# Attention and two MLPs on one core: three score buffers for four, and buffers of routing data given free at another point

### Which function is being tuned?

```python
scores = scale * np.matmul(q, k.transpose(0, 1, 3, 2))
scores = np.where(mask, scores + bias[None], -1000000000.0)   # 0 <= i - j < 128, slope by head
attn = softmax(scores); x = np.matmul(attn, v)                # (2304, 512)
r = np.maximum(x @ w_in, 0.0); x = (s * (r * r) + b) @ w_out
noisy_logits = x @ w_gate + np.log1p(np.exp(x @ w_noise)) * noise
top2 = np.argpartition(-noisy_logits, 2, axis=1)[:, :2]       # top2_w: softmax of the two
for e in range(E):
    for k in range(2):
        mask = top2[:, k] == e
        h = np.maximum(x[mask] @ w1[e], 0.0)
        out[mask] += top2_w[mask, k, None] * (h @ w2[e])
```

### What was edited?

The ring of score buffers `x_sc` has three places in place of four, so that `add_bias(i)` waits for the transposes of unit i - 3. The remainders of the first two weight chunks are taken one beat earlier in the head. In an expert's tile `meta_used` is no longer raised when the indices are done but by the instruction that writes `out_to`. In a block the routing data is no longer copied to a tile of its own (`carried_1`): the indices are worked out from `rows_1` itself, and `b_meta_used` is raised by the instruction that writes `out_to_1`.

```diff
-XS = 4
+XS = 3
...
-        carried_1 = sb("carried_1", [P, 1, RW - DM], F32)
...
                 for i in range(LEAD):
                     head_beat(i)
-                    if LEAD - 2 <= i < LEAD:
-                        rest_of_weights(i - (LEAD - 2), i - (LEAD - 2))
+                    if LEAD - 3 <= i < LEAD - 1:
+                        rest_of_weights(i - (LEAD - 3), i - (LEAD - 3))
...
                             dve.sem_inc(meta_ready, 1)
-                            dve.sem_inc(meta_used, 1)
                         if c == 4:
                             dve.wait_ge(out_done, e * (BLK2 * 16))
-                            dve.tensor_scalar(out_to[:], sought[:, 1, :], NOWHERE, None, ALU.add)
+                            dve.tensor_scalar(out_to[:], sought[:, 1, :], NOWHERE, None, ALU.add
+                                              ).then_inc(meta_used, 1)
...
                 def single(e, i):
                     dve.wait_ge(b_rows_in, i * 16 + 16)
-                    dve.tensor_copy(carried_1[:], rows_1[:, :, DM:RW]).then_inc(b_meta_used, 1)
-                    dve.wait_ge(b_meta_used, i + 1)
-                    indices(b_meta, i, carried_1[:], 1, start_f[:, bass.ds(i, 1)], y_from_1[:])
+                    indices(b_meta, i, rows_1[:, :, DM:RW], 1, start_f[:, bass.ds(i, 1)], y_from_1[:])
                     dve.sem_inc(b_meta_ready, 1)
...
                     dve.wait_ge(b_out_done, i * 16)
-                    dve.tensor_scalar(out_to_1[:], sought[:, 1, 0:1], NOWHERE, None, ALU.add)
+                    dve.tensor_scalar(out_to_1[:], sought[:, 1, 0:1], NOWHERE, None, ALU.add).then_inc(b_meta_used, 1)
```

### What did one profiled run look like?

How to read it: one execution, slowest core, us unless ns; L and a number is a source line. 1 busy time by engine, 2 the same in 40 slices (tenths; PEclk the granted TensorE clock), 3 DMA queues, 4 the chain that set the end, 5 groups by cost and what they waited for, 6 DMA issues and landing times.

```text
span 1135.1 us, 18418 instructions
## 1 busy us (share of the span) xinstructions
PE 1055.2 (93%) x5845; PEld 922.1 (81%) x5846; DVE 663.5 (58%) x1984; ACT 480.4 (42%) x988; POOL 126.6 (11%) x130
## 2 busy tenths in 40 slices
PE   5699799999999999999992999999999999999996
PEld 4588699888889888988972979897978879789794
DVE  6777575867766676664556545454545535436422
ACT  6666464556556555444441423232423323223211
POOL 0000000110020020020022121112121121111211
PEclk9799899999999999999995999999999999999999
DMA  6479942343342242132353424252522524323312
GB/s 184 138 230 335 343 158 84 105 135 91 103 140 87 81 154 78 58 113 75 112 170 128 158 75 153 90 183 68 179 96 75 177 91 151 127 81 127 106 46 92
DMA packets 80146, 146.96 MB, mean 129 GB/s; under 512 B 12748, under 2 KB 13388, under 8 KB 80080
## 3 DMA queue, kind: packets, MB, share of 16 engines
q1 hardware_dynamic: 70640, 125.91, 35.0%
q0 software_dynamic: 9440, 20.22, 5.0%
HBM read 109.31 MB, written 47.57 MB: 138 GB/s over the span
## 4 chain that ended last, share of the span: by engine, by line
PE 75%; DVE 6%; issue 5%; DMA 4%; SPq 4%; ACT 4%; POOL 1%; DVEq 0%; ACTq 0%; POOLq 0%
PE bank L1211 21%; PE bank L1213 21%; PE bank L1212 21%; PE bank L1192 3%; DMA rows<-rows_scratch 2%; PE bank L1179 2%; DMA stage_a<-in_w_second 2%; PE bank L1237 1%; PE bank L1158 1%; PE bank L1323 1%; DVE x_sc L789 1%; PE bank L1159 1%; PE bank L1330 1%; ACT x_sc L584 1%; SPq L365 1%
## 5 line engine op out<-in xcount | busy, mean ns | idle before, releaser
L1211 PE MATMUL bank<-w_hi,g_hi 128*128 128x512 f32 x312 | 127.8, 410 | 1.3 <-DVE g_lo L1111 0.7
L1213 PE MATMUL bank<-w_hi,g_lo 128*128 128x512 f32 x312 | 122.6, 393 | 0.0
L1212 PE MATMUL bank<-w_lo,g_hi 128*128 128x512 f32 x312 | 121.7, 390 | 0.0
L644 ACT ACTIVATE relu<-bank 128x384 f32<-128x384 f32 x96 | 47.1, 491 | 163.8 <-PE bank L1213 156.4
L844 DVE SCALAR_TENSOR_TENSOR relu<-relu,sb_scale 128x384 f32<-128x384 f32 x96 | 59.2, 617 | 69.4 <-ACT relu L644 68.4
L740 ACT ACTIVATE g_hi<-bank 128x384 fp32r<-128x384 f32 x64 | 31.5, 491 | 159.4 <-PE bank L1213 159.4
L507 POOL DMA_INDIRECT rows_scratch<-x,slot x36 | 38.8, 1077 | 530.6 <-DVE x L925 521.5
L1077 DVE SCALAR_TENSOR_TENSOR g_lo<-bank,g_hi 128x384 fp32r<-128x384 f32 x64 | 35.5, 555 | 82.4 <-ACT g_hi L740 75.9
L838 DVE TENSOR_TENSOR w_now_lo<-stage_a,w_now_hi 128x1024 fp32r<-128x1024 f32 x48 | 58.7, 1223 | 31.7 <-ACT w_now_hi L638 29.1
L584 ACT ACTIVATE x_sc<-x_sc,least 128x256 f32<-128x256 f32 (+1 forms) x144 | 69.8, 487 | 15.8 <-DVE least L789 15.6
L789 DVE CUSTOM_DVE_ANT_0 x_sc<-bank,nbias 128x256 f32<-128x256 f32 (+1 forms) x144 | 52.8, 404 | 30.9 <-PE bank L1159 22.5
(11 more groups left out here) (208 smaller groups left out, 2799.4 us busy)
## 6 DMA issues: line engine op xcount, KB each, us to landing
stage_a<-in_w_first SPq DMA_DIRECT2D x92, 256.0 KB
stage_a<-in_w_second SPq DMA_DIRECT2D x92, 256.0 KB
qk_raw<-in_qk SPq DMA_DIRECT2D x144, 128.0 KB, 2.9
y_scratch<-x SPq DMA_DIRECT2D x21, 768.0 KB, 8.7
stage_b<-in_w_first SPq DMA_DIRECT2D x28, 256.0 KB
stage_b<-in_w_second SPq DMA_DIRECT2D x28, 256.0 KB
rows_scratch<-x SPq DMA_DIRECT2D x24, 258.0 KB, 8.2
rows<-rows_scratch SPq DMA_DIRECT2D x8, 774.0 KB, 6.7
```

What stands on the lines that cost most here:

```text
L644: act.activation(relu[:, (t * C1 + c) % GR, :], h_bank[c % 2][:, 0:TOK1], ACT.Relu).then_inc(relu_ready, 1)
L1211: pe.matmul(psum, lh, rh, start=(first and n == 0), stop=False)
L1212: pe.matmul(psum, lh, rl, start=False, stop=False)
L1213: done = pe.matmul(psum, ll, rh, start=False, stop=(last and n == len(pairs) - 1))
```

### How long did it take before?

| | |
|---|---|
| median of 3 runs | 1137.44 us (1136.85 to 1140.42) |
| profiled execution | 1136.85 us, span 1135.1 us |
| PE, PEld, DVE, ACT, POOL busy | 93%, 81%, 58%, 42%, 11% |
| chain that ended last | PE 75%, DVE 6%, issue 5%, DMA 4%, SPq 4%, ACT 4% |
| granted TensorE clock, mean | 0.974 |

### What was predicted before the run?

TensorE, with 93% of the span and 75% of the chain, was taken to pay every hold in full. 1137.4 + 54 + 3 = about 1195 us, leaned to 1197 for the clock; 8 in 10 between 1183 and 1216.

### Faster or slower?

Change in run time: +8.1%.

The changed kernel takes 1229.95 us (median of 4 runs, 1229.63 to 1230.3) against 1137.14 us of the kernel before (median of 4, 1134.48 to 1140.42): a ratio of 1.0814, 95% interval 1.0786 to 1.0844. It is 92.8 us slower. The range given ended at 1216 us.

What follows compares the result with a forecast made beforehand.

Steps and rivals of the forecast that it cites:

- The wait: 17 blocks of the last stage: transpose of next rows some 3.1 us later; 17 x 3.2 = about 54 us.
- The clock: Stalls of 3 us may lower the granted clock for a few microseconds; forecast leaned from about 1195 to 1197 us.
- The head: Earlier weight remainders make VectorE wait 1.2 us for ScalarE's rounding; 3 us more before the MLP's first product.
- One score buffer less: Third buffer less costs a transposition's wait at most, taken as nothing.
- the tiles' later release: Later release of the large tile's rows is hidden behind some ten microseconds of products, so adds nothing.
- The copy: In the 17 blocks, the copy that goes away is 17 x 0.16 us of VectorE, off the chain.
- The other side: Load lands while TensorE still works, head gains from earlier weights: 1134 us; faster was given 0.02.

### Why was the prediction right in kind and too small?

**The cause of the measured outcome.** In each of the 17 blocks of the experts, the load of the next block's rows may now start only when VectorE has written `out_to_1`, behind the second half of `g_lo`. TensorE reaches the transpose of these rows at the same moment, and stands for 3.54 to 3.89 us, 62.9 us in all where it was 6.0 us: 56.9 us. Behind every one of the 17 waits the granted clock falls to 0.50 for some microseconds (5.2 us in the first block), which lengthens TensorE's busy time in the experts from 493.65 to 528.94 us: 35.3 us. In sum the experts take 90.8 us longer (55.5 us more idle, 35.3 us more busy), of the 91.7 us by which the profiled span grew. With the block's part of the change undone alone the kernel took 1136.92 us, with that part made alone 1226.03 us, beside 1136.34 us of the kernel before.

**The wait: right.** The prediction built the wait as release, 0.89 us to SyncE's issue, 2.06 us to the transpose, worked out some 3.1 us a block, took 3.2, and came to 17 x 3.2 = 54 us more. The trace has 56.9 us, 3.35 us a block. In the changed kernel's first block the pieces are 0.87 us (667.92 to 668.79) and 2.73 us (668.79 to 671.52). The second was mis-sized, because it was read from an issue whose record was only 0.01 us wide. In the kernel before, the transposes that waited came 2.06 to 2.17 us behind the four issues with a record of at most 0.01 us, and 2.73 to 3.02 us behind the four with one of 0.31 to 0.70 us. The issues of the changed kernel are all 0.33 to 0.37 us wide, and there the load takes 2.7 us to land at the median. That the sum came so near all the same is in part luck: in the block that the prediction read, the release came 0.5 us behind the moment at which TensorE could have begun the transposes (667.59 against 667.1), in the changed kernel's first block at that moment (667.92 against 667.88), which took back most of the missing 0.7 us. The Trainium skill, "SBUF — State Buffer", section "The DMA setup-cost knee", says that every transfer pays about 2 us that don't scale with its bytes; the 2.7 us of a 258 KB load agree, being no less than that. If it holds here, a smaller block would not have hidden behind a release this late either; no run tried one.

**The clock: this is the step that failed.** The prediction saw that stalls of 3 us may lower the granted clock, quoted the 0.50 between 48 and 52 us in the kernel before, and then added 2 us for the whole kernel. What it should have done is to price one stall and multiply by 17. A price could be worked out ahead from the kernel's own rows: at 0.50 a matmul of 512 columns takes twice its 0.23 us, so each microsecond at the half clock gives half a microsecond of work away. If the 4 us of that window had been taken for each block, it would have been 17 x 2 = 34 us, and the forecast 1229 us. That figure is hindsight in part: the window had been cut by hand, the stretch before it was one in which TensorE was busy 1.40 of 4.00 us in pieces, and no row showed that a single wait of 3 us would bring the clock down every time. It would have been an estimate with a chance of its own, and it got 2 us in its place. The measured mean is 35.3 / 17 = 2.1 us a block. That it is the clock, and the clock by idleness, is shown by the kernel in which the wait was filled with 14 matmuls that nobody reads: the load came as late, 54.7 us of matmuls (17 x 14 x 0.23) had to be run in addition, and it took 1191.17 us, 38.8 us less than the changed kernel, with the clock of the experts at 0.99 and the busy time of the useful work back to 495.3 us. The Trainium skill, "TensorE: Matmul & The Clock Gate", section "HAM oscillation — how this bites in real kernels", describes just this: a wait for a DMA between stretches of work throttles the clock, and the next stretch starts cold, every time. The trace agrees: 17 waits of 17 with a granted clock of 0.50 behind them, and 0.92 for the experts where it was 0.99.

**The head: right in direction at its own place, and not measurable in the time.** The prediction took 3 us for the first two weight remainders, taken one beat earlier. VectorE did wait for ScalarE's rounding, twice 1.28 us. The first product of the MLP began at 57.83 us and not at 55.88, 1.95 us later. In the run without the block's part, where all of this stays, it began 1.5 us later, and the ratio was 1.0017 with an interval of 0.9996 to 1.0038, which holds 1 and also the 3 us. One score buffer less and the tiles' later release, taken as nothing, lie in the same 1.0017.

**The copy: right.** Its 17 x 0.16 us were said to be off the chain. Without the copy but with the release moved up behind the index instructions the kernel took 1136.65 us, ratio 1.0003.

**The other side.** The forecast's counter-case, 1134 us, was that the load lands while TensorE still works and the head gains. The first needed a release some 3.6 us earlier than it is (0.87 and 2.73 us), and the head gained nothing. It was rightly given a small chance.

### What carries over to other kernels?

When a buffer is given free by a semaphore, look at which instruction raises it and count from there: wait, issue and landing of the next load, here 3.6 us, must fit before the engine that wants the data gets there. A release that is bound to a later instruction only because it is convenient can cost a round trip per iteration, though not one instruction is added. And price a new wait of TensorE twice, once for its length and once for the half clock behind it: here a wait of 3.7 us cost 2.1 us more behind it.

### What did the runs show of the hardware?

The second price wasn't paid by the short waits of these runs: in the kernel before, the granted clock reads 1.00 from 626 to 1120 us over seven waits for the same load of up to 1.7 us, and with the block put back alone it was 1.00 over eight of at most 1.1 us:

```profile
626.00:1120.00 494.00, 485.28 (x2409) 415.93 (x2408) 240.93 (x671) 144.15 (x223) 82.85 (x80) 1.00 0.36 117
```

How long the low clock lasts isn't quite the same from one wait to the next. Behind the wait at 671.5 us it read 0.50 for 5.2 us, behind the one at 690.7 us it read 0.68 over 5.3 us, and in the last block the transposes still ran at full speed (0.66 us for four, where 1.11 us is the half clock) and the matmuls slowed a moment later:

```profile
1212.14 0.66 PE L1327 MATMUL bank<-ident,rows 128*128 128x128 f32 x4 [3.67 <-DMA rows<-rows_scratch]
1212.55 0.48 PE L1208 MATMUL bank<-w_other_hi,g_hi 128*128 128x512 f32 x1
1212.87 0.57 PE L1209 MATMUL bank<-w_other_lo,g_hi 128*128 128x512 f32 x1
1213.24 0.63 PE L1210 MATMUL bank<-w_other_hi,g_lo 128*128 128x512 f32 x1
```

What happens to the clock between a wait of 1.7 us and one of 3.5 us was not tried.
